# Averaging x with banded matrices first, then one pass over x with a running column maximum, in a chain of three layers on one core

**Trace summary.** How to read it: one execution, slowest core, us unless ns; L and a number is a source line. 1 busy time by engine, 2 the same in 40 slices (tenths; PEclk the granted TensorE clock), 3 DMA queues, 4 the chain that set the end, 5 groups by cost and what they waited for, 6 DMA issues and landing times. The chain is left out here.

```text
span 941.4 us, 25959 instructions
## 1 busy us (share of the span) xinstructions
PE 883.7 (94%) x7807; PEld 715.0 (76%) x7808; DVE 635.2 (67%) x1524; ACT 460.8 (49%) x961; POOL 347.4 (37%) x385
## 2 busy tenths in 40 slices
PE   6999989998786979999999999999999999999995
PEld 5999979996543447888777777777777778777773
DVE  3132254458489959888777777777777777777773
ACT  2222221223141645555666666666666666666662
POOL 6000000001001033333346666656666566666552
PEclk9999998999765979999999999999999999999998
DMA  7457897999986022333344444454444444444541
GB/s 247 135 168 242 248 347 217 320 334 257 283 216 220 0 73 79 90 90 89 103 110 112 114 111 112 106 116 110 110 116 106 112 110 114 110 113 105 117 113 26
DMA packets 93722, 138.89 MB, mean 148 GB/s; under 512 B 10764, under 2 KB 63356, under 8 KB 91752
## 3 DMA queue, kind: packets, MB, share of 16 engines
q1 hardware_dynamic: 75224, 120.77, 43.3%
q0 software_dynamic: 17536, 16.91, 10.8%
q10 hardware_dynamic: 912, 0.52, 0.2%
HBM read 63.41 MB, written 27.77 MB: 97 GB/s over the span
## 5 line engine op out<-in xcount | busy, mean ns | idle before, releaser
L1600 PE MATMUL ps<-w2hl,x_ring 128*128 x1848 | 339.4, 327 | 0.0
L1252 DVE SCALAR_TENSOR_TENSOR x_ring<-ps,x_ring 128x512 f16<-128x512 f32 x462 | 297.0, 685 | 17.7 <-ACT x_ring L748 14.5
L748 ACT ACTIVATE x_ring<-ps 128x512 f16<-128x512 f32 x462 | 250.7, 594 | 107.7 <-PE ps L1579 105.1
L1600 PEld LDWEIGHTS ps<-w2hl,x_ring 128*128 128x128 f16 x1848 | 171.3, 98 | 90.7 <-issue 1.0
L600 POOL DMA_INDIRECT stage<-pay_rows,row_id x146 | 142.7, 978 | 256.6 <-PE ps L1579 187.9
L611 POOL DMA_INDIRECT out_rows<-x_ring,row_id x146 | 182.6, 1250 | 58.3 <-issue 42.5
L1604 PE MATMUL ps<-w2hl,x_ring 128*128 x1848 | 190.9, 247 | 1.0 <-DVE x_ring L1252 1.0
L1604 PEld LDWEIGHTS ps<-w2hl,x_ring 128*128 128x128 f16 x1848 | 160.0, 98 | 31.4 <-DVE x_ring L1252 1.3
L1579 PE MATMUL ps<-c,x_ring 96*128 96x128 f16 x1848 | 142.5, 220 | 0.5 <-DVE c L1245 0.5
L1579 PEld LDWEIGHTS ps<-c,x_ring 96*128 96x128 f16 x1848 | 120.8, 98 | 0.8 <-issue 0.7
L754 ACT ACTIVATE x_ring<-ps,scl 128x192 f32<-128x192 f32 x146 | 61.6, 422 | 116.0 <-PE ps L1604 116.0
(11 more groups left out here) (329 smaller groups left out, 718.1 us busy)
## 6 DMA issues: line engine op xcount, KB each, us to landing
x_ring<-a_room SPq DMA_DIRECT2D x231, 192.0 KB
x_ring<-in_x SPq DMA_DIRECT2D x14, 1536.0 KB, 7.2
stage<-in_moe_w SPq DMA_DIRECT2D x24, 768.0 KB, 11.4
out_rows<-zero SPq DMA_DIRECT2D x14, 768.0 KB, 10.4
a_room<-in_moe_w SPq DMA_DIRECT2D x13, 768.0 KB, 11.6
gate_room<-in_moe_w SPq DMA_DIRECT2D x8, 768.0 KB, 12.5
stage<-pay_rows,row_id POOLq DMA_INDIRECT x146, 2.8
out_rows<-x_ring,row_id POOLq DMA_INDIRECT x146, 2.3
```

What stands on the lines that cost most here:

```text
L748: a.activation(hh[:, m % 2, 4 * half:4 * half + 4, :].rearrange("p j q -> p (j q)"), ps[:, 2 + 2 * (m % 2) + half, :], ACT.Relu).then_inc( ...
L1252: last = v.scalar_tensor_tensor(hl[:, m % 2, 4 * half:4 * half + 4, :].rearrange("p j q -> p (j q)"), ps[:, 2 + 2 * (m % 2) + half, :], 0. ...
L1600: t_.matmul(ps[:, 6 + b % 2, 0:2 * D], hh[:, m % 2, j, :], w, start=k == 0 and j == 0, stop=False)
```

**Starting point.**

- median of 3 runs: 943.09 us (942.78 to 944.14)
- span of the profiled execution: 941.4 us
- the profiled execution's own time: given by its span alone; the 3 timed runs are other executions
- expert blocks, from 345 us to the end: 596 us
- TensorE (PE) busy: 883.7 us (94%)
- VectorE (DVE) busy: 635.2 us (67%)
- ScalarE (ACT) busy: 460.8 us (49%)
- GpSimd (POOL) busy: 347.4 us (37%)
- moved by DMA: 138.89 MB
- first matmul: at 9.34 us
- first matmul of the slot experts: at 225.90 us
- first matmul of the blocks' first layer: at 341.81 us

**Computes.**

```python
x_pad = np.concatenate([np.zeros((B, pad, D), dtype=np.float32), x], axis=1)
x_unf = x_pad[:, idx, :].reshape(B, S, K, H, group)
out = np.einsum('hk,bskhg->bshg', w, x_unf)
...
logits = x @ phi
d = logits - logits.max(0, keepdims=True)
d = np.exp(d)
d /= d.sum(0, keepdims=True) + 1e-09
slot_input = d.T @ x
...
    h = np.maximum(slot_input[e] @ w1[e], 0.0)
    slot_out[e] = h @ w2[e]
...
return (c @ slot_out).astype(np.float32)
...
noisy_logits = logits + noise_scale * noise
top2 = np.argpartition(-noisy_logits, 2, axis=1)[:, :2]
...
        h = np.maximum(x[mask] @ w1[e], 0.0)
        out[mask] += top2_w[mask, k, None] * (h @ w2[e])
```

**Modification.** Token t·128+p now lies on partition p. The taps come first, as a banded 128x128 matrix for each head, with a small matrix of 32 rows for the six tokens that come from the block ahead (`conv`, `edges`). The averaged x is transposed for the logits, and kept for the slot sums of the same step. A step takes 8 blocks of 128 tokens; 14 steps replace the two passes, and a running maximum rescales the slot sums (`slot_sum`). x is read once. w2 of the top-2 layer is read once, scaled and split expert by expert. The scale for the product with w1 is taken from that product instead of from w1's largest magnitude, so w1 is also read once; its low half moves from TensorE and ScalarE to VectorE. The stores of zeros to the output are issued between the loads of x. The scatter has row numbers of its own (`row_out`), two more VectorE operations ahead of the blocks and three in the lists of the spare tokens.

```diff
--- before.py
+++ after.py
...
-    x_v = x.rearrange("b s d -> (b s) d").rearrange("(p t) d -> p t d", t=T)
-    noise_v = noise.rearrange("(p t) e -> p t e", t=T)
...
+    x_v = x.rearrange("b s d -> (b s) d").rearrange("(t p) d -> p t d", p=P)
+    noise_v = noise.rearrange("(t p) e -> t (p e)", p=P)
...
-            def load_x(n):
-                if n >= 2:
-                    sp.wait_ge(x_used, n - 1)
-                b = n % NCH
-                sp.dma_start(x_ring[:, n % 2, :, :], x_v[:, b * CH:(b + 1) * CH, :]).then_inc(x_in[n % 2], 16)
-            def load_w1(n, src):
-                if n >= WR:
-                    sp.wait_ge(w1s_used, n - WR + 1)
-                sp.dma_start(w1s(n), src[n % E]).then_inc(w1s_in[n % WR], 16)
...
+            def load_x(i):
+                if i >= 2:
+                    sp.wait_ge(cv_ps, 8 * (i - 1))
+                sp.dma_start(x_ring[:, i % 2, :, :], x_v[:, i * CH:(i + 1) * CH, :]).then_inc(x_in[i % 2], 16)
+            def load_tail(i):
+                first = (-i * CH) % (T // B)
+                parts = [(0, CH)] if first >= CH else [(a, b) for a, b in ((0, first), (first + 1, CH)) if a < b]
+                for g in range(4):
+                    for a, b in parts:
...
-            for n in range(E):
-                load_w1(n, t_w1_v)
-                load_w2(n, t_w2_v)
-                if n + 2 < NCH:
-                    load_x(n + 2)
-                if n == 1:
-                    sp.wait_ge(consts, 1)
-                if n:
-                    zero_out(n - 1)
-            load_x(NCH)
-            load_x(NCH + 1)
...
+            load_tail(1)
+            for k in range(4):
+                load_t2(k)
+            load_x(2)
+            load_tail(2)
+            load_w1(0)
+            load_w1(1)
+            load_w1(4)
+            sp.wait_ge(consts, 1)
+            for k in range(3):
+                zero_out(k)
+            load_x(3)
+            load_tail(3)
+            for k in range(3, 7):
+                zero_out(k)
+            load_x(4)
+            load_tail(4)
+            load_t2(4)
+            for k in range(7, 11):
+                zero_out(k)
+            load_x(5)
+            load_tail(5)
+            load_t2(5)
+            load_t2(6)
+            for k in range(11, T // 8 + 1):
+                zero_out(k)
+            load_x(6)
+            load_tail(6)
+            load_t2(7)
+            sp.wait_ge(cv_ps, 8 * (NSB - 1))
+            load_w1(2)
+            sp.wait_ge(cv_ps, 8 * NSB)
+            load_w1(3)
+            load_w1(5)
+            sp.wait_ge(lg_ps, STEPS)
+            load_w1(6)
+            for e in range(3):
+                sp.wait_ge(w2_lo, 5 + e)
+                load_w2(e)
+            sp.wait_ge(w1s_used, 2)
+            load_w1(7)
+            load_w2(4)
+            sp.wait_ge(w2_lo, 8)
+            load_w2(3)
+            sp.wait_ge(w1s_used, 4)
+            load_w2(5)
+            sp.wait_ge(w1s_used, 6)
+            load_w2(6)
+            load_w2(7)
...
+            for u in range(STEPS + 1):
+                if u in MAX_AT:
+                    k = MAX_AT[u]
+                    e = T2_ORDER[k]
+                    pool.wait_ge(part_max, k + 1)
+                    g.partition_all_reduce(w2g[:, e:e + 1], w2m[:, e:e + 1], P, RMAX).then_inc(max_all, 1)
+                if u in (2, 6):
+                    pool.wait_ge(cv_ps, 8 * (u // 2 + 1))
+                    g.memset(tail[:, 1, (-CH * (u // 2 + 2)) % (T // B), :], 0.0).then_inc(tail_zero, 1)
+                if u:
+                    rows = cg[:, ST * (u - 1):ST * u, 0:NS]
+                    pool.wait_ge(c_rec, u)
+                    g.tensor_tensor(rows, rows, rst[:, 1, ST * (u - 1):ST * u].unsqueeze(2).to_broadcast([P, ST, NS]),
+                                    ALU.mult).then_inc(c_ready, 1)
...
+            def column_exp(u):
+                act.wait_ge(nm_ready, u + 1)
+                if u >= 2:
+                    act.wait_ge(rows_ps, 2 * u - 2)
+                a.activation(lgt[:, u % 2, :], ps[:, 6, 0:2 * P], ACT.Copy).then_inc(d_exp, 1)
+                a.activation(dt[:, u % 2, :], ps[:, 6, 0:2 * P], ACT.Exp, bias=nmh[:, u:u + 1],
+                             accum_out=ssum[:, u:u + 1]).then_inc(d_exp, 1)
+            def d_rows(u):
+                act.wait_ge(rows_ps, 2 * u + 1)
+                if u >= 2:
+                    act.wait_ge(g_ps, u - 1)
+                a.activation(d_row[:, u % 2, :], ps[:, 6, 2 * P:4 * P], ACT.Copy).then_inc(d_ready, 1)
...
+            for u in range(STEPS + 1):
+                if u < STEPS:
+                    if u:
+                        act.wait_ge(lg_ps, u)
+                    turned(u, 0)
+                if u:
+                    column_exp(u - 1)
+                if u == STEPS:
+                    act.wait_ge(nm_own, 1)
+                    a.activation(fh[:, :], nmh[:, :], ACT.Exp, scale=-1.0, bias=mrg[:, 0:1]).then_inc(f_exp, 1)
+                if u < STEPS:
+                    turned(u, 2)
+                    turned(u, 3)
+                if u:
+                    d_rows(u - 1)
+                    c_rows(u - 1)
+                for k in HIGH_AT.get(u, ()):
+                    high_half(k)
+                if u + 2 < 2 * NSB:
+                    for g in (1, 3):
+                        conv_out(u + 2, g)
...
-            def a_high(i):
-                act.wait_ge(a_ps, 2 * i + 2)
-                a.activation(a_halves[:, i, 0, :], ps[:, i, :], ACT.Copy).then_inc(a_hi, 1)
-            def a_low(i):
-                act.wait_ge(a_sub, i + 1)
-                a.activation(a_halves[:, i, 1, :], ps[:, i, :], ACT.Copy).then_inc(a_lo, 1)
...
+                a.activation(cT_room[:, i * BANK:(i + 1) * BANK], ps[:, i, :], ACT.Abs,
+                             accum_out=l1[:, i:i + 1]).then_inc(l1_ready, 1)
+            act.wait_ge(sk_ready, 1)
+            for i in range(E // 2):
+                a.activation(a_halves[:, i, 0, :], ps[:, i, :], ACT.Copy, scale=sk[:, i:i + 1]).then_inc(a_hi, 1)
...
+            def column_max(u):
+                dve.wait_ge(lg_ps, u + 1)
+                step(v.tensor_reduce(mrg[:, 3:4], ps[:, 6, 0:2 * P], AX.X, ALU.max))
+                if u:
+                    v.scalar_tensor_tensor(nmh[:, u:u + 1], mrg[:, 3:4], -1.0, nmh[:, u - 1:u], ALU.mult, ALU.min
+                                           ).then_inc(nm_ready, 1)
+                else:
+                    v.tensor_scalar(nmh[:, 0:1], mrg[:, 3:4], -1.0, None, ALU.mult).then_inc(nm_ready, 1)
+                dve.wait_ge(nm_ready, u + 1)
...
+            def w2_top(k):
+                dve.wait_ge(t2_in[k % 4], 16 * (k // 4 + 1))
+                e = T2_ORDER[k]
+                v.tensor_reduce(w2m[:, e:e + 1], t2s(k), AX.XY, ALU.max, apply_absolute_value=True).then_inc(part_max, 1)
...
+            def slot_sum(u):
+                dve.wait_ge(g_ps, u + 1)
+                bank = 7 if u + 1 < STEPS else 1
+                if u:
+                    dve.wait_ge(r_ready, u)
+                    v.scalar_tensor_tensor(g_acc[:, :], g_acc[:, :], rsc[:, u:u + 1], ps[:, bank, 2 * P:2 * P + D],
+                                           ALU.mult, ALU.add).then_inc(g_sum, 1)
+                else:
+                    v.tensor_copy(g_acc[:, :], ps[:, bank, 2 * P:2 * P + D]).then_inc(g_sum, 1)
...
+            for u in range(STEPS + 1):
+                if u:
+                    column_max(u - 1)
+                if u < STEPS:
+                    if u:
+                        dve.wait_ge(lg_ps, u)
+                    dve.wait_ge(xt_ps, 4 * u + 2)
+                    v.tensor_copy(xt[:, 0, BANK:2 * BANK], ps[0:DC, xt_bank(u, 1), :]).then_inc(xt_dve, 1)
+                    if u - 1 in MAX_AT:
+                        w2_scale(MAX_AT[u - 1])
+                    if u in MAX_AT:
+                        w2_top(MAX_AT[u])
+                    for k in LOW_AT.get(u, ()):
+                        low_half(k)
+                    if u:
+                        c_centre(u - 1)
+                        c_sum(u - 1)
+                        slot_sum(u - 1)
...
+            def a_low(i):
+                dve.wait_ge(a_hi, i + 1)
+                v.scalar_tensor_tensor(a_halves[:, i, 1, :], ps[:, i, :], sk[:, i:i + 1], a_halves[:, i, 0, :],
+                                       ALU.mult, ALU.subtract).then_inc(a_lo, 1)
...
+            def conv(r, g):
+                s, h = r // 2, 2 * g + r % 2
+                unit_free(pe, 4 * r + g if r < 2 else 8 * r - 4 + g)
+                if r % 2 == 0 and g == 0:
+                    pe.wait_ge(x_in[s % 2], 16 * (s // 2 + 1))
+                t_.matmul(ps[:, cv_bank(r, g), 0:COLS], toep[:, h, :], x_ring[:, s % 2, :, h * GRP:(h + 1) * GRP],
+                          start=True, stop=False, skip_group_check=True)
...
+            def edges(r):
+                s = r // 2
+                if r % 2 == 0:
```

(253 more changed lines are left out.)

566 lines of the change are left out of this document (202 added, 364 removed).

**Outcome.** The kernel now needs 6.6% less time.

The kernel takes 880.55 us after the change (median of 5 runs, 878.72 to 884.13) and 943.43 us before (5 runs, 942.78 to 944.14): a ratio of 0.9337, 95% interval 0.9318 to 0.9356. The profiled execution spans 882.4 us instead of 941.4; it is the slowest of the five, 884.13 us, 3.6 us above the median.

| from, to | before, us | after, us | difference |
|---|---|---|---|
| start, first matmul of the slot experts | 225.90 | 163.19 | -62.7 |
| to the first matmul of the gates | 29.99 | 29.83 | -0.2 |
| to the first matmul of the lookup tables | 50.76 | 54.32 | +3.6 |
| to the first block's first layer | 35.16 | 35.30 | +0.1 |
| to the end | 599.59 | 599.76 | +0.2 |

What follows compares the result with a forecast made beforehand. TensorE was taken to bound the kernel up to 221 us; with one pass, slots are ready at about 153 us instead of 226. So 943 - 73 - 3 = 867 us, range 846 to 892.

Steps and rivals of the forecast that it cites:

- Main cause: Up to 221 us: TensorE bounds two passes over x; one pass of 14 steps replaces them, a gain of 73 us.
- The start and the step on TensorE: Pass over x: band matrices delay the start to about 25 us; a step needs 7.3 to 9.3 us of TensorE.
- the edge matmuls on four row strips: In each step of the pass: 0.7 us if the four row strips overlap, 2.7 us if not.
- The mean step: Pass over x: 8.6 us a step, 120 us for all 14 steps.
- The chain around TensorE: In each step, from logits to column maximum, exponent, transposes and slot rows: adds perhaps 1 us.
- the forecast's strongest danger: Pass over x: a lasting lower clock doubles a step to 17 us, kernel about 985 us; slower was given 0.03.
- Transfers close behind: Pass over x: it moves about 31 MB, 107 us at 290 GB/s, so transfers are close behind the steps.
- The stages behind: Slot and gate stages: length kept within some 5 us, VectorE gets the low halves; 3 us subtracted from the kernel.
- the transfer wait: Slot and gate stages: a transfer wait goes, set against VectorE's low halves; 3 us subtracted for these stages.
- merge behind the last step: End of the pass over x: the merge takes 8 us, slots ready at about 153 us.
- the 76 us forecast: Whole kernel: 73 us gained before the slots are ready and 3 us behind, taken from 943 us.

**Why the prediction was right, and where its sum was off.**

**Main cause.** Two passes over x, with 204 us of TensorE between 9.3 and 221 us (125.18, 71.87, and 7.03 between them), became one with 122 us. TensorE had been busy for 125.18 of 127.10 us and 71.87 of 73.70 us in the two, so its work was their length. The slot experts start at 163.19 us instead of 225.90, 62.7 us earlier; the stages behind give 3.7 us of that back, and the profiled kernel is 59.0 us shorter. The prediction named this mechanism and its direction, and 880.55 us lie in its range of 846 to 892 us, 13.5 us above its 867. That the range held is owed to the 25 us on its upper side: nothing in the sum stood for the some 20 us that GpSimd added.

**The start and the step on TensorE: right.** The first step was forecast for 25 us and began at 24.20. A step (8 blocks of 128 tokens) was put at 8.6 us, of it 7.3 us of TensorE if the edge matmuls on four row strips overlap, 9.3 if not. They do: four take 0.76 us to the next start, where one full band matmul takes 0.65. A step that waits for 0.24 us only takes 7.95 us. The Trainium skill (TensorE: Matmul & The Clock Gate, Part 3 on packing small matmuls) gives 3.07 times for four such strips at 512 columns; if one strip alone takes the 0.65 us of a full matmul, this trace has 4 x 0.65 / 0.76 = 3.4 times at 384.

**The mean step: the term that was too small.** The chain around TensorE was given 1 us a step, priced from VectorE and ScalarE alone; GpSimd was not priced. Fourteen steps took 134.3 us (24.20 to 158.51), 9.6 us each, where 120 us were forecast. GpSimd stood still for 5.8 to 11.4 us (5.8 to 9.2 us where its operand was there all the while) at each change between the all-reduce of w2's maximum and the multiplication of the rows of c; VectorE waited for the all-reduce, and TensorE for VectorE. With the multiplication moved to VectorE the kernel took 860.36 us and the slot experts started at 141.50 us, 21.7 us earlier; with the all-reduces replaced by copies, 862.00 us and 142.53 us. So these changes cost some 20 us of the kernel. Without them the fourteen steps took 113.9 us with the multiplication on VectorE, under the 120 forecast: the term was short by GpSimd alone. The Trainium skill (GPSIMD Engine Reference, Instruction dispatch) says that the first call to a freshly loaded kernel pays a load of about 6 us; the gaps are near that or longer, and here they came back at every change. That a load of code is what fills them no run here shows. The profile's two queues for instructions moved 8 and 5 packets between 24 and 165 us in the change, and as many in both runs without the gaps, so what fills them stays open.

**The clock: the forecast's strongest danger, in small.** The prediction's way to a slower kernel was a clock that stays low and doubles the steps, 985 us in all. It stayed at 1.00 (2.4 GHz) from 85 to 109 us, with waits of 0.6 us and less, and was granted 0.81 from 109 to 163 us, in part the lower level of 1.2 GHz, behind the long waits: the stretch from the slot rows to the next step took 5.87 us after a wait of 5.63 us (119.54 to 125.41) and 3.38 us undisturbed (106.20 to 109.58). With the multiplication on VectorE it was granted 1.00 from 109 to 141 us. It was a consequence of the waits, 2.5 us in that step, and is part of the 20 us.

**Transfers close behind: right.** The prediction put 31 MB and 107 us of transfers close behind the steps' 120; 30.5 MB moved on the main queue between 24 and 165 us. With all zeros taken out of the pass, the DMA share from 13 to 109 us fell from 1.05 to 0.76, and the kernel took 877.74 us (875.57 to 880.78), against 878.72 to 884.13 us. A full queue was not the bound. With the multiplication on VectorE, and so without GpSimd's gaps, TensorE waited for a chunk of x three times, 5.5 us in all: the transfers were that close.

**The stages behind: wrong in sign.** The slot and gate stages were to lose 3 us, because a transfer wait goes; the slot stage kept its length (29.83 us for 29.99), and the gate stage grew by 3.6 us, 50.76 to 54.32. The step that failed is the weight given to the transfer wait. TensorE's waits for transfers in the two stages only fell, from 7.8 to 5.0 us, and in the gate stage they set nothing, because VectorE is the path there, before (the first line) and after (the others):

```profile
275.00:300.00 25.00, 17.95 (x128) 9.69 (x121) 22.80 (x51) 4.55 (x8) 3.65 (x8) 0.66 0.94 284
215.82 0.62 PE L1619 MATMUL ps<-cv_room,slot_out 96*32 96x512 f32 x2 [2.87 <-DMA x_ring<-in_moe_w]
223.51 2.75 PE L1629 MATMUL ps<-ones,gate_room 128*112 128x1 f16 x28 [5.26 <-DVE gate_room L1163]
```

VectorE is busy for 22.80 of 25.00 us before, and for 22.02 of 23.80 us after (223.5 to 247.3 us), and behind the wait for the transfer TensorE waits 5.26 us more for VectorE. VectorE's four passes for the low halves take 2.72 us; with zeros in their place, filled in by GpSimd, the stage took 51.5 us, at the same granted clock in its first 14.5 us (0.50 for 0.51). The other 0.8 us answers to VectorE's four small operations for the scales, 221.78 to 222.5 us, by the trace alone. Start 0.8 us early, steps 14.3 us long, merge behind the last step 4.7 us instead of 8, and 3.7 us lost behind instead of 3 gained: that is the 17 us between the 59.0 us of the profile and the 76 us forecast. By the medians 13.5 us are missing; the profiled execution lies 3.6 us above its median.

**What to carry to other kernels.**

Price every engine in a loop, the idle one too: GpSimd was busy for 14 us of a pass of 139 us and added about a sixth of it, through two operations that are short by themselves. Keep it to one kind of work in a loop, or read a gap with the reason issue as a price of its own, by where it stands and by when the operand came. A DMA share of 1 says that the queue is full, not that somebody waits for it; ask for the waits of the engine that sets the end.

**What the runs showed of the hardware.**

In this kernel GpSimd went from an all-reduce over partitions to a multiplication of two tensors, or back, only after 5.8 to 11.4 us without an operation; where its operand was there from the start, 5.8 to 9.2 us. An all-reduce behind an all-reduce started 0.1 us after VectorE's operand (101.33 us, with the multiplication on VectorE), and so did copies and multiplications in turn (94.12 us, with copies for the all-reduces). Where the operand came late enough the gap cost nothing: the all-reduce over the slot matrices, which comes behind multiplications, started at 219.38 us, 0.1 us after VectorE's operand and 51.6 us after GpSimd's last operation.
